# Attention followed by two feed-forward layers on one core: a window of 232 keys per query block, the 8 global keys as a narrow product

## The edit

The window shrinks from 256 to 232 keys: 8 global ones, 96 before the block, 128 of its own. In SBUF the keys of a sequence are now kept once, block by block (896 columns instead of 1408, with the 8 global keys found at the head of each half), and the scores of a step are made by two products for each head: one of 224 adjacent keys, and one of the 8 global keys. The bias, the maximum, the exponential and the division work on 232 columns. The probabilities still lie in slots of 256, whose first 24 columns are zeroed once, and they are transposed and multiplied with the values in full as before; the values of the preceding block come in three loads that leave out the rows not used, with 24 rows zeroed once. Queries and keys of a sequence come in 5 loads instead of 4, the values in 3 instead of 1.

```diff
-WIN = 2 * P
-MAX_LOCAL = P - GLOBALS + 1
-KW = P + (BLOCKS - 1) * WIN
+BACK = 96
+PREV = GLOBALS + BACK
+WIN = PREV + P
+MAX_LOCAL = BACK + 1
+FIRST_KEYS = BLOCKS // 2 * P
+KEY_COLS = S + P
+PACK = 2 * P
+GAP = PACK - WIN
+KW = P + (BLOCKS - 1) * PACK
...
         def load_qk(b, pair_no, halves=(0, 1)):
 
             for half in halves:
-                for dst, src, part in ((q_sb, q_t, Q_COLS[half]), (k_sb, k_win, K_COLS[half])):
-                    sp.dma_start(dst[b][:, part], src[b, pair_no][:, part]).then_inc(qk_loaded[b][half], 16)
+                loaded, part = qk_loaded[b][half], Q_COLS[half]
+                keys, packed = k_sb[b], k_win[b, pair_no]
+                sp.dma_start(q_sb[b][:, part], q_t[b, pair_no][:, part]).then_inc(loaded, 16)
+                if half == 0:
+                    own = packed[:, 0:BLOCKS // 2 * PACK].rearrange("p (n c) -> p n c", c=PACK)[:, :, 0:P]
+                    sp.dma_start(keys[:, 0:FIRST_KEYS].rearrange("p (n c) -> p n c", c=P), own).then_inc(loaded, 16)
+                else:
+                    at_, third = FIRST_KEYS + PACK, P + (BLOCKS // 2 - 1) * PACK
+                    sp.dma_start(keys[:, FIRST_KEYS:at_], packed[:, third:third + PACK]).then_inc(loaded, 16)
+                    sp.dma_start(keys[:, at_:KEY_COLS].rearrange("p (n c) -> p n c", c=P),
+                                 own_keys(b, pair_no, BLOCKS // 2 + 1, BLOCKS)).then_inc(loaded, 16)
...
         def load_v(b, pair_no):
-            sp.dma_start(v_sb[b][:], v_win[b, pair_no]).then_inc(v_loaded[b], 16)
+
+            src, left, kept = v_win[b, pair_no], slice(BLOCKS, 2 * BLOCKS - 1), slice(P - BACK, P)
+            sp.dma_start(v_sb[b][kept], src[kept]).then_inc(v_loaded[b], 16)
+            sp.dma_start(v_sb[b][0:P - BACK, 0:BLOCKS], src[0:P - BACK, 0:BLOCKS]).then_inc(v_loaded[b], 16)
+            sp.dma_start(v_sb[b][GAP:P - BACK, left], src[0:GLOBALS, left]).then_inc(v_loaded[b], 16)
...
-                pbuf, lo = n % PB, 0 if n % BLOCKS else P
+                pbuf, lo = n % PB, 0 if n % BLOCKS else PREV
...
-                    pv, j = probs[pbuf][:, h, lo:WIN], n % 2 * 2 + h
+                    pv, j = probs[:, pbuf, h, GAP + lo:PACK], n % 2 * 2 + h
...
-            act.activation(probs[pbuf][:, h, lo:WIN], negs[n % NB_NEGS][h][:, lo:WIN], ACT.Exp, scale=-1.0,
+            act.activation(probs[:, pbuf, h, GAP + lo:PACK], negs[n % NB_NEGS][h][:, lo:WIN], ACT.Exp, scale=-1.0,
...
+        dve.memset(probs[:].rearrange("p n h c -> p (n h) c")[:, :, 0:GAP], 0.0).then_inc(zeros_ready, 1)
+        for b in range(B):
+            dve.memset(v_sb[b][0:GAP, BLOCKS:2 * BLOCKS - 1], 0.0).then_inc(zeros_ready, 1)
...
-        of_globals = dist[:].rearrange("p (n c) -> p n c", c=P)[:, 0:3:2, 0:GLOBALS]
-        dve.scalar_tensor_tensor(of_globals, keyno[:], nl_col, of_globals, ALU.max, ALU.min).then_inc(dve_step, 1)
-        dve.wait_ge(dve_step, 4)
+        for i in range(2):
+            of_globals = dist[:, i * WIN:i * WIN + GLOBALS]
+            dve.scalar_tensor_tensor(of_globals, keyno[:], nl_col, of_globals, ALU.max, ALU.min).then_inc(dve_step, 1)
+        dve.wait_ge(dve_step, 5)
...
-            for h in range(2):
-                r = slice(h * D, (h + 1) * D)
-                kc = slice(WIN * i - P, WIN * i + P) if i else slice(0, P)
-                dst = scores_of(n, h)[:, 0 if i else P:WIN]
-                mm = pe.matmul(dst, q_sb[b][r, i * P:(i + 1) * P], k_sb[b][r, kc], start=True, stop=True)
+            own, far = key_block(i), key_globals(i)
+            parts = [(slice(PREV, WIN), slice(own, own + P))]
+            if i:
+                parts = [(slice(GLOBALS, WIN), slice(own - BACK, own + P)), (slice(0, GLOBALS), slice(far, far + GLOBALS))]
+            for cs, ks in parts:
+                for h in range(2):
+                    r = slice(h * D, (h + 1) * D)
+                    mm = pe.matmul(scores_of(n, h)[:, cs], q_sb[b][r, i * P:(i + 1) * P], k_sb[b][r, ks],
+                                   start=True, stop=True)
             mm.then_inc(scores_ready, 1)
```

More of the change, by code:

```diff
@@ L84, in attention_feed_forwards @@
     tok_raw = at("tok_raw", [P, KT, T], F32, TOK_LO)
-    slot_bytes = 4 * (S + KW + (2 * BLOCKS - 1) * P)
+    slot_bytes = 4 * (S + KEY_COLS + (2 * BLOCKS - 1) * P)
     q_sb = [at(f"q_sb{b}", [P, S], F32, B_HI + b * slot_bytes) for b in range(B)]
-    k_sb = [at(f"k_sb{b}", [P, KW], F32, B_HI + b * slot_bytes + 4 * S) for b in range(B)]
-    v_sb = [at(f"v_sb{b}", [P, 2 * BLOCKS - 1, P], F32, B_HI + b * slot_bytes + 4 * (S + KW)) for b in range(B)]
+    k_sb = [at(f"k_sb{b}", [P, KEY_COLS], F32, B_HI + b * slot_bytes + 4 * S) for b in range(B)]
+    v_sb = [at(f"v_sb{b}", [P, 2 * BLOCKS - 1, P], F32, B_HI + b * slot_bytes + 4 * (S + KEY_COLS)) for b in range(B)]
     w = WORK
@@ L99, in attention_feed_forwards @@
     w += 4 * KB
-    probs = [at(f"probs{i}", [P, 2, WIN], F32, w + i * SLICE) for i in range(PB)]
+    probs = at("probs", [P, PB, 2, PACK], F32, w)
     w += PB * SLICE
-    probs_t = [at(f"probs_t{i}", [P, 2, 2 * WIN], F32, B_LO + 16 * KB + i * 2 * SLICE) for i in range(TB)]
+    probs_t = [at(f"probs_t{i}", [P, 2, 2 * PACK], F32, B_LO + 16 * KB + i * 2 * SLICE) for i in range(TB)]
     w = WORK + 22 * KB
@@ L113, in attention_feed_forwards @@
     warm = at("warm", [P, P], F32, B_LO + 16 * KB)
-    keyno = at("keyno", [P, 2, GLOBALS], F32, B_LO)
+    keyno = at("keyno", [P, GLOBALS], F32, B_LO)
     small = at("small", [P, 160], F32, WORK + 28 * KB + 512)
@@ L208, in turned_at @@
     def turned_at(n, r, first):
-        return banks(4 + r, 1)[:, n % 2 * WIN + first * D:n % 2 * WIN + (first + 1) * D]
+        return banks(4 + r, 1)[:, n % 2 * PACK + first * D:n % 2 * PACK + (first + 1) * D]
     def sem(name):
@@ L222, in attention_feed_forwards @@
     bias_ready, pool_bias = sem("bias_ready"), sem("pool_bias")
-    dve_step, dve_counts = sem("dve_step"), sem("dve_counts")
+    dve_step, dve_counts, zeros_ready = sem("dve_step"), sem("dve_counts"), sem("zeros_ready")
     qk_loaded = [[sem(f"qk_loaded{b}{half}") for half in range(2)] for b in range(B)]
@@ L275, in attention_feed_forwards @@
     Q_COLS = (slice(0, HALF), slice(HALF, S))
-    K_COLS = (slice(0, P + 2 * WIN), slice(P + 2 * WIN, KW))
+    QK_STEP, V_STEP = (32, 48), 48
     AHEAD, SCORES_AHEAD, SUMS_AHEAD = 6, 8, 4
@@ L279, in attention_feed_forwards @@
     DONE_B0 = HEADS - BLOCKS
-    SETUP_STEPS, STEPS_PER_PAIR = 4, 2
+    SETUP_STEPS, STEPS_PER_PAIR = 5, 2
     WARM_UP = 7
@@ L312, in out_columns, with own_keys, key_block, key_globals @@
         return pr, slice(first, first + HALF)
+    def own_keys(b, pair_no, first, last):
+        own = k_win[b, pair_no][:, P:KW].rearrange("p (n c) -> p n c", c=PACK)
+        return own[:, first - 1:last - 1, P:PACK]
+    def key_block(i):
+        return i * P if i < BLOCKS // 2 else FIRST_KEYS + P + (i - BLOCKS // 2) * P
+    def key_globals(i):
+        return 0 if i < BLOCKS // 2 else FIRST_KEYS
     def windowed(eng):
@@ L326, in load_qk @@
             for half in halves:
-                for dst, src, part in ((q_sb, q_t, Q_COLS[half]), (k_sb, k_win, K_COLS[half])):
-                    sp.dma_start(dst[b][:, part], src[b, pair_no][:, part]).then_inc(qk_loaded[b][half], 16)
-        def load_first_qk():
[L332 to L336, removed]
+                loaded, part = qk_loaded[b][half], Q_COLS[half]
@@ L338, in load_v @@
+        def load_first_qk():
+            two, third = slice(0, PACK), slice(PACK, PACK + P)
+            sp.dma_start(q_sb[0][:, two], q_t[0, 0][:, two]).then_inc(first_loaded, 16)
+            sp.dma_start(k_sb[0][:, two], k_win[0, 0][:, P:P + PACK]).then_inc(first_loaded, 16)
+            sp.dma_start(q_sb[0][:, third], q_t[0, 0][:, third]).then_inc(qk_loaded[0][0], 16)
+            sp.dma_start(k_sb[0][:, third], k_win[0, 0][:, 2 * PACK:2 * PACK + P]).then_inc(qk_loaded[0][0], 16)
         def load_v(b, pair_no):
-            sp.dma_start(v_sb[b][:], v_win[b, pair_no]).then_inc(v_loaded[b], 16)
+            src, left, kept = v_win[b, pair_no], slice(BLOCKS, 2 * BLOCKS - 1), slice(P - BACK, P)
+            sp.dma_start(v_sb[b][kept], src[kept]).then_inc(v_loaded[b], 16)
+            sp.dma_start(v_sb[b][0:P - BACK, 0:BLOCKS], src[0:P - BACK, 0:BLOCKS]).then_inc(v_loaded[b], 16)
+            sp.dma_start(v_sb[b][GAP:P - BACK, left], src[0:GLOBALS, left]).then_inc(v_loaded[b], 16)
@@ L384, in _ @@
                 for half in range(2):
-                    sp.wait_ge(qk_loaded[b][half], 32)
-                sp.wait_ge(v_loaded[b], 16)
+                    sp.wait_ge(qk_loaded[b][half], QK_STEP[half])
+                sp.wait_ge(v_loaded[b], V_STEP)
             with sp.Fori(0, BLOCKS) as i:
@@ L392, in _ @@
                         sp.dma_start(fq[:], q_t[b, pr][:, bass.ds(i * P, P)]).then_inc(f_loaded, 16)
-                        own = k_win[b, pr][:, 0:KW - P].rearrange("p (n c) -> p n c", c=WIN)[:, :, 0:P]
```

(27 more changed lines are left out.)

## The computation

```python
def _attn_ref(q, k, v, n_global, n_local):      # (2, 8, 768, 64), 8 global, 96 local
   scores = scale * np.matmul(q, k.transpose(0, 1, 3, 2))
   rel = pos[:, None] - pos[None, :]
   is_global = pos[None, :] < int(n_global)
   is_local = (rel >= 0) & (rel < int(n_local))
   keep = is_global | is_local
   dist = np.where(is_global & ~is_local, float(n_local), np.abs(rel))
   scores = scores + -slopes[:, None, None] * dist[None, :, :]
   scores = np.where(keep, scores, -1000000000.0)
   scores = scores - np.max(scores, axis=-1, keepdims=True)
   a = np.exp(scores)
   a = a / (np.sum(a, axis=-1, keepdims=True) + 1e-09)
   return np.matmul(a, v)

def reference(**kwargs):
    x = attention, laid out as 1536 tokens x 512
    x = _moe_ref(x, ...)          # 512 -> 2048, a rational function, -> 512
    return _moe2_ref(x, ...)      # 512 -> 1024, softmax gate and norm, -> 512
```

## The kernel as it stood

| | before |
|---|---|
| median of 3 runs | 472.89 us (472.85 to 473.04) |
| profiled execution | 472.88 us, its span 471.0 us |
| granted TensorE clock | 1.00 |
| PE busy | 463.3 us (98%) |
| PEld busy | 379.3 us (81%) |
| DVE busy | 397.6 us (84%) |
| ACT busy | 287.3 us (61%) |
| POOL busy | 92.4 us (20%) |
| attention in the span | about 0 to 63 us |

### Its profile

The page is one execution under the profiler, slowest core; times in us unless marked ns, Lnnn a source line. Parts: engine busy times, 40 slices in busy tenths (PEclk is TensorE's granted clock), DMA queues, the critical chain, the costliest instruction groups (busy, mean ns, idle before and its releaser), DMA issues.

```text
span 471.0 us, 7456 instructions
## 1 busy us (share of the span) xinstructions
PE 463.3 (98%) x2734; PEld 379.3 (81%) x2734; DVE 397.6 (84%) x728; ACT 287.3 (61%) x500; POOL 92.4 (20%) x159
## 2 busy tenths in 40 slices
PE   7899999999999999999999999999999999999997
PEld 5677778778888888888888888888888888888887
DVE  6899988999999979898989899999588889675770
ACT  6999997756666566455555655554445645654451
POOL 5989950000000000000000000000193043010100
PEclk9999999999999999999999999999999999999999
DMA  8999854000000000000023422330500000011011
GB/s 273 376 354 338 308 235 182 1 0 1 0 1 0 0 1 1 1 0 0 2 89 93 152 91 91 111 107 27 180 0 24 22 24 24 0 46 45 1 45 47
DMA packets 13719, 38.79 MB, mean 82 GB/s; under 512 B 1776, under 2 KB 4464, under 8 KB 12528
## 3 DMA queue, kind: packets, MB, share of 16 engines
q1 hardware_dynamic: 12096, 33.04, 19.4%
q0 software_dynamic: 1296, 5.24, 3.7%
q10 hardware_dynamic: 288, 0.01, 0.0%
HBM read 35.13 MB, written 3.15 MB: 81 GB/s over the span
## 4 chain that ended last, share of the span: by engine, by line
PE 90%; DVE 7%; ACT 2%; issue 1%; DMA 0%; DVEq 0%
PE ps L1570 8%; PE ps L1569 8%; PE ps L1571 8%; PE ps L1499 8%; PE ps L1500 8%; PE ps L1501 8%; PE ps L1634 4%; PE ps L1636 4%; PE ps L1462 4%; PE ps L1635 4%; PE ps L1425 3%; PE ps L1443 3%; PE ps L1644 3%; PE ps L1642 3%; PE ps L1643 3%; PE ps L1616 2%
## 5 line engine op out<-in xcount | busy, mean ns | idle before, releaser
L1499 PE MATMUL ps<-tok_hi,bank_a_hi 128*128 128x512 f32 x192 | 75.3, 392 | 0.8 <-DVE poly L1116 0.6
L1569 PE MATMUL ps<-gate_hi,bank_b_hi 128*128 128x512 f32 x192 | 74.8, 390 | 0.2 <-issue 0.2
L1501 PE MATMUL ps<-tok_hi,bank_a_lo 128*128 128x512 f32 x192 | 74.7, 389 | 0.0
L1500 PE MATMUL ps<-tok_lo,bank_a_hi 128*128 128x512 f32 x192 | 74.7, 389 | 0.0
L1571 PE MATMUL ps<-gate_hi,bank_b_lo 128*128 128x512 f32 x192 | 74.7, 389 | 0.0
L1570 PE MATMUL ps<-gate_lo,bank_b_hi 128*128 128x512 f32 x192 | 74.7, 389 | 0.0
L656 ACT ACTIVATE quad<-ps 128x1024 f32<-128x1024 f32 x23 | 23.7, 1029 | 51.2 <-DVE rest L1130 51.2
L581 ACT ACTIVATE probs<-negs,small 128x256 f32<-128x256 f32 (+1 forms) x96 | 45.8, 481 | 0.7 <-DVE small L952 0.4
L488 POOL TENSOR_SCALAR probs<-probs,small 128x256 f32<-128x256 f32 (+1 forms) x96 | 44.1, 480 | 9.2 <-DVE small L963 9.1
L1499 PEld LDWEIGHTS ps<-tok_hi,bank_a_hi 128*128 128x128 f32 x192 | 36.1, 188 | 9.5 <-DVE poly L1116 1.4
L659 ACT ACTIVATE absh<-ps,small 128x1024 f32<-128x1024 f32 x23 | 25.7, 1116 | 29.1 <-PE ps L1571 29.1
(11 more groups left out here) (175 smaller groups left out, 1013.2 us busy)
## 6 DMA issues: line engine op xcount, KB each, us to landing
v_sb<-in_v_win SPq DMA_DIRECT2D x8, 704.0 KB, 6.2
bank_a_raw<-in_w_in SPq DMA_DIRECT2D x4, 1024.0 KB, 8.4
bank_b_raw<-in_w_out SPq DMA_DIRECT2D x4, 1024.0 KB, 7.2
k_sb<-in_k_win SPq DMA_DIRECT2D x8, 384.0 KB, 7.3
q_sb<-in_q_t SPq DMA_DIRECT2D x15, 192.0 KB, 4.6
out_dram<-out_sb SPq DMA_DIRECT2D x11, 256.0 KB, 2.0
k_sb<-in_k_win SPq DMA_DIRECT2D x7, 320.0 KB, 5.1
bank_a_raw<-in_w_in SPq DMA_DIRECT2D x8, 256.0 KB, 2.7
```

Source lines behind the costliest of these rows:

```text
L1499: pe.matmul(banks(bank, 1), bank_a_hi[:, f, ws], x_hi, start=(k == 0), stop=False)
L1500: pe.matmul(banks(bank, 1), bank_a_hi[:, f, ws], x_lo, start=False, stop=False)
L1501: mm = pe.matmul(banks(bank, 1), bank_a_lo[:, f, ws], x_hi, start=False, stop=(k == KT - 1))
L1569: pe.matmul(banks(4 + k, 1), bank_b_hi[:, f, ws], g_hi, start=first, stop=False)
```

## On the chip

New time over old: 1.0128, so slower.

The changed kernel takes 479.78 us (median of 6 runs, 476.95 to 481.59), against 472.99 us before (6 runs beside it): a ratio of 1.0128, 95% interval 1.0108 to 1.0147, so 6.8 us slower. The kernel before varied by 0.24 us over its 6 runs, the changed one by 4.6 us. Two of the six runs had the full mean TensorE clock, and they took 476.95 and 477.33 us; the four others had a mean granted clock of 0.989 to 0.996 and took 479.77 to 481.59 us.

A forecast was written before the change was run, and what follows sets the result against it. The prediction took TensorE and ScalarE to be full in the attention. 3.4 us of added TensorE work, less 2.4 hidden in the wait for ScalarE and 0.2 at the start, gave +0.8 us: 473.7 us, range 470.8 to 476.6.

The forecast's parts named there:

- the loads are smaller, I give the start -0.2 us: At the kernel's start: smaller loads of the changed kernel were to save 0.2 us.
- 8 weight loads of 36 ns: In the attention scores: 4 narrow products, 8 records, add about 0.29 us of TensorE work for two steps.
- the hiding: In the attention: 2.4 us of TensorE's 3.4 us of added work were to vanish in its wait for ScalarE.
- The wait of 4.0 us: TensorE's only named wait in the attention, for ScalarE's copy, about 0.2 us a pair of steps; counted on to hide work.
- The exponential: On ScalarE in the attention: 24 fewer columns save 20 ns each, 1.6 us over 80 exponentials.
- the strongest way to the other side: Narrow loads hide wholly, ScalarE stays the limit, 1.6 us and 0.4 at the start come out: 470.9 us; faster had 0.34.

## Looking back

### Why the prediction was wrong

The kernel was forecast at 473.7 us, 0.8 us slower, within 470.8 to 476.6. It took 479.8, 6.8 us slower and outside the range. The direction with the larger chance (0.42 for slower) was right, the size was not, and the direction was in part luck: about half of the loss comes from the loads, which the forecast had down as a gain.

**Main cause.** There are two causes, of about equal weight. With all loads put back as before, the changed kernel took 476.5 us; so 3.3 us of the 6.8 are the new loads, and the 3.5 left are the narrow products of 8 keys less what the shorter window gives back.

The first cause, which the forecast had with the wrong sign, is that the values come in three loads that cover 96, 32 and 8 of the 128 rows. With the values put back into one load and nothing else, the time was the same 476.5 us. Where the scores are made by one product, these loads cost more: 480.2 us against 472.8 with the values in one load, 7.4 us; with the keys loaded as before too, 483.4 against 471.7 us, 11.7 us. Three loads that each cover all 128 rows cost nothing (472.0 us). The second is the narrow product of 8 keys: added alone to the kernel before it takes the time from 472.9 to 476.7 us, 3.8 us. The two do not add up:

| median us | values in one load | values in three loads by rows |
|---|---|---|
| one product of 232 keys | 472.8 | 480.2 |
| products of 224 and 8 keys | 476.5 | 479.8 |

Beside the narrow products the row loads cost 3.3 us instead of 7.4; with the row loads in place, taking the narrow products away gains nothing in the median, since TensorE then waits for keys and values instead (6.6 us in all in the trace, where the kernel before waited 1.2 us for keys and not for values). That it asks for its data sooner when its own work is shorter is my reading of this. The right column is uncertain by some us, as the clock fell in most of those executions and not in all: at the full clock they took 476.6 us (one execution) and 477.0 and 477.3 (two).

**The step that failed first: "the loads are smaller, I give the start -0.2 us".** The loads cost 3.3 us in its place. Bytes were counted, and the time of the DMA engines was not. The queue of the sync engine moved 30.45 MB instead of 33.04, but took 100.4 us of the 16 engines instead of 91.4; in every profile with values by rows it took 100 to 107 us, in every other one 91 to 96. The profile before had hinted that this mattered: from 5 to 20 us the DMA share was 1.01. That leaves no room for a slower load, and the first key load for the second pair of heads landed at 18.96 us, after TensorE had stood still for 2.7 us. Behind it TensorE was granted half its clock for 3 us, which cost 1.8 us more. The four runs with a mean clock below 1 took 479.8 to 481.6 us, the two others 477.0 and 477.3, so a good part of what the loads cost is the clock.

The Trainium skill, "SBUF — State Buffer", section "The DMA setup-cost knee (why "@ 1 MiB" ≠ asymptote)", says that a transfer bound by DMA should use all 128 partitions in the largest single transfer that can be had. By the first half of that rule the values by rows would be the costly change, and the runs agree: 7.4 us. The second half did not bind here, as three loads by columns were as fast as one. What within the three loads by rows is slow, the 96 rows, the 32 or the 8, was not tried, and stays open.

**The narrow product: cost right, hiding wrong.** The forecast took 8 weight loads of 36 ns for two steps, 0.29 us. Measured are 0.32 us, 40 ns each: with the old loads the scores of two steps take 1.16 us with the narrow ones and 0.84 without. A product that has 8 columns to stream is thus paid at about the spacing of its weight loads; whether the weights or some other fixed cost of a product sets it was not separated. The Trainium skill, "TensorE: Matmul & The Clock Gate", section "LDWEIGHTS (loading the stationary operand)", says that a weight load's time goes by the columns of the weights and not by their rows; both products load the same 128 columns, and the records of the score loads agree, 182 to 195 ns with a median of 188 in either kernel. The columns are not all, though: the loads of the transposes, of the same shape of 64x128, took 138 ns.

The step that failed here is the hiding: 2.4 of 3.4 us were to vanish in TensorE's wait for ScalarE, so that the narrow products, with the shorter window, would add 1.0 us. With all loads as before they added 3.7 us (476.5 against 472.8). Where the narrow product alone was added, three pairs of steps went from 7.38 to 7.95 us, 0.57 us for some 0.75 of added work (twice 0.32 and once 0.11), so about a quarter vanished where the forecast had 70%. The wait of 4.0 us belonged to the weight loads. The matmuls that go with them stood still for 0.1 us, so it was no free time; the chain of waits, which showed TensorE end to end, had been the better witness.

**What was right.** The exponential fell by 17 ns (500 to 483) where 20 was forecast, and 80 of them were to give up to 1.6 us. With all loads as before and one product the kernel took 471.7 us, 1.1 us faster (ratio 0.9977, interval 0.9967 to 0.9987). That is the gain of the shorter window when nothing else is changed for it. It is near the 470.9 us that the strongest way to the other side had named, but that way needed the narrow loads to hide wholly, and they did not.

**What stays open.** With values by rows and both products, the same key loads taken from adjacent columns instead of runs of 512 bytes gave 476.0 us for 479.8, though the time of the DMA engines stayed at 100.7 us. Most of this is the clock: it fell in one execution of five there and in four of six of the changed kernel, and at the full clock the two are 1.2 us apart (475.6 to 476.5 against 477.0 and 477.3). With one product and the values in one load the short runs cost 1.1 us. My reading is that near the limit of the DMA engines small shifts decide whether TensorE waits once and loses its clock, but this is argued and not shown.

### What to carry to other kernels

Where the DMA share of a stretch is near 1, a load is priced by the time it takes the engines and not by its bytes: leaving out rows saved 0.5 MB of values and cost 7.4 us, while leaving out columns of the keys in runs of 512 bytes saved 2.1 MB and cost 1.1 us. Neither saving paid here; of the two, leaving out rows is the one to avoid. A product of a few columns is not cheap for being narrow, here 40 ns for each one of 8 columns. Packing its few keys next to the others makes one product of the two, and one product took 471.7 us where two took 476.5; a kernel that packs all 232 keys right was not built. Undo suspects in a setting where the next limit does not hide them: with the narrow products in place, the value loads seemed to cost 3.3 us, and without them 7.4. And look at the clock of each execution before two medians are compared.

### What the runs showed of the hardware

- Three loads over 96, 32 and 8 rows took more engine time than one of 128 rows with more bytes: 100.4 against 92.1 us of the queue for 30.45 against 30.94 MB, both with two products and keys in short runs.
- Runs of 512 bytes cost the DMA engines little here: with one product and the values over all rows, 18368 packets with 30.94 MB took 93.5 us of engine time, and 12096 packets with 33.04 MB, all loads as before, took 94.5 (20.1% of 470.3 us). The same 12096 packets took 91.4 us in the kernel before, so a few us are no difference.
- TensorE was granted 0.50 of its clock from 19 to 22 us after it had stood still from 16.3 to 19.0, and in another run from 13 to 19 us after a stretch of 1 us with 0.22 us of work. In the trace of the kernel before TensorE did nothing from 12 to 13 us and kept its full clock, and in that of the changed kernel it worked for 0.20 us from 12 to 13 us and kept it too.
